# First head's query and key loads in halves at the head of the queue, constants on another queue, and that head's chunk products ahead of the next head's scores

### What does this kernel compute?

```python
def _attn_ref(q, k, v, lam):
    ...
    Dmask = np.where(rel >= 0, lam[:, None, None] ** rel[None, :, :], 0.0)
    ...
    for b in range(nb):
        sl = slice(b * block, (b + 1) * block)
        qb, kb, vb = (q[:, :, sl], k[:, :, sl], v[:, :, sl])
        intra = np.einsum('bhic,bhjc->bhij', qb, kb) * Dmask[None]
        intra = np.einsum('bhij,bhjd->bhid', intra, vb)
        inter = np.einsum('bhid,bhde->bhie', qb * lam_pow[None], kv_state)
        out[:, :, sl] = intra + inter
        rev_pow = lam[:, None, None] ** (block - 1 - pos[None, :, None])
        kb_dec = kb * rev_pow[None]
        kv_state = lam_block[None, :, None, None] * kv_state + np.einsum('bhsd,bhse->bhde', kb_dec, vb)
    return out.astype(np.float32)
```

### What does the change do?

`WARM` goes from 4 to 3. The first head's kT and qT are loaded as two halves of 384 positions each, first on SyncE's queue, with a semaphore for each half; `lamb` and `ex` go to ScalarE's queue, around `ident`. The scores of the first head wait for their half alone. The four products of `keep_warm` are gone. The first head's chunk products stand ahead of its state products and of the second head's scores; the other heads keep their order.

```diff
-WARM = 4
+WARM = 3
...
+        s_first = [sem(f"first_head_half_loaded_{i}") for i in range(2)]
...
+        def wait_qk(engine, h, half):
+
+            if h == 0:
+                engine.wait_ge(s_first[half], 32)
+            elif half == 0:
+                engine.wait_ge(s_qk[h % NI], loaded(h) - (32 if h % NI == 0 else 0))
+
...
         @block.sync
         def _(sp):
-            sp.dma_start(lamb[:, :], lam.partition_broadcast(L)).then_inc(s_lam, 16)
-            sp.dma_start(ex[:, :, :], expo).then_inc(s_ex, 16)
+            for half in range(2):
+                cols = slice(half * HALF, (half + 1) * HALF)
+                sp.dma_start(kTs[:, 0, cols], kT[0, :, cols]).then_inc(s_first[half], 16)
+                sp.dma_start(qTs[:, 0, cols], qT[0, :, cols]).then_inc(s_first[half], 16)
             for h in range(H):
...
-                sp.dma_start(kTs[:, i, :], kT[h]).then_inc(s_qk[i], 16)
+                if h:
+                    sp.dma_start(kTs[:, i, :], kT[h]).then_inc(s_qk[i], 16)
...
-                sp.dma_start(qTs[:, i, :], qT[h]).then_inc(s_qk[i], 16)
+                if h:
+                    sp.dma_start(qTs[:, i, :], qT[h]).then_inc(s_qk[i], 16)
...
             def decay_q(h):
-                pool.wait_ge(s_qk[h % NI], loaded(h))
+                wait_qk(pool, h, 0)
+                wait_qk(pool, h, 1)
...
+            act.dma_start(lamb[:, :], lam.partition_broadcast(L)).then_inc(s_lam, 16)
             act.dma_start(ident[:, :], idpad).then_inc(s_id, 16)
+            act.dma_start(ex[:, :, :], expo).then_inc(s_ex, 16)
...
             def scores(h):
-                pe.wait_ge(s_qk[h % NI], loaded(h))
                 for half in range(2):
+                    wait_qk(pe, h, half)
...
-            def keep_warm(n):
-
-                for _ in range(n):
-                    mm(bank[7][:, 0:L], ident[:, 64:64 + L], ident[:, 64:64 + L], start=True, stop=True)
-
...
             scores(0)
-            pe.wait_ge(s_id, 16)
-            state_products(0)
-            keep_warm(4)
...
-            for h in range(H):
-                if h + 1 < H:
-                    scores(h + 1)
-                else:
-                    pe.wait_ge(mask_done, 2 * H)
-                    mix_half(0, 0, range(4), 0)
-                if h:
-                    turn(h - 1)
+            def within_chunks(h):
                 for c in range(NC):
                     if c % NA == 0:
                         pe.wait_ge(mask_done, 2 * h + c // NA + 1)
...
+            pe.wait_ge(s_v[0], loaded(0) // 2)
+            within_chunks(0)
+            state_products(0)
+            pe.wait_ge(s_id, 16)
+            for h in range(H):
+                if h + 1 < H:
+                    scores(h + 1)
+                else:
+                    pe.wait_ge(mask_done, 2 * H)
+                    mix_half(0, 0, range(4), 0)
+                if h:
+                    turn(h - 1)
+                    within_chunks(h)
                 if h + 1 < H:
                     state_products(h + 1)
```

### Where does the old version spend its time?

How to read it: one execution, slowest core, us unless ns; L and a number is a source line. 1 busy time by engine, 2 the same in 40 slices (tenths; PEclk the granted TensorE clock), 3 DMA queues, 4 the chain that set the end, 5 groups by cost and what they waited for, 6 DMA issues and landing times.

```text
span 579.0 us, 9534 instructions
## 1 busy us (share of the span) xinstructions
PE 565.3 (98%) x3602; PEld 501.1 (87%) x3602; DVE 359.7 (62%) x634; ACT 253.2 (44%) x510; POOL 244.6 (42%) x241
## 2 busy tenths in 40 slices
PE   7999999999999999999989999999999999999997
PEld 6889887989898987899869978998888988989996
DVE  5676868676643895376969953769754643443333
ACT  2565434655544453334454533344453344344330
POOL 3342236366634453304767533047654333333311
PEclk9999999999999999999999999999999999999999
DMA  8980211422322120211112202111212122221142
GB/s 306 378 309 3 72 37 42 141 66 72 92 74 72 56 73 19 73 55 55 37 56 72 74 19 73 56 54 37 74 54 91 55 74 72 74 64 50 52 145 110
DMA packets 24157, 49.11 MB, mean 85 GB/s; under 512 B 2472, under 2 KB 3632, under 8 KB 24112
## 3 DMA queue, kind: packets, MB, share of 16 engines
q1 hardware_dynamic: 23520, 46.70, 23.8%
q0 software_dynamic: 448, 1.71, 1.0%
q10 hardware_dynamic: 144, 0.10, 0.1%
HBM read 45.35 MB, written 3.15 MB: 84 GB/s over the span
## 4 chain that ended last, share of the span: by engine, by line
PE 77%; DVE 16%; issue 3%; ACT 2%; DMA 1%; SPq 0%; DVEq 0%; ACTq 0%
PE banks L1095 12%; PE banks L1094 12%; PE banks L1093 12%; PE banks L1358 10%; PE banks L1360 9%; PE banks L1361 9%; DVE al L705 3%; PE banks L1172 2%; PE banks L1118 2%; PE banks L1181 2%; DVE u L875 2%; PE banks L1154 2%; DVE snap L992 1%; DVE h0l L778 1%; PE banks L1197 1%
## 5 line engine op out<-in xcount | busy, mean ns | idle before, releaser
L338 POOL TENSOR_TENSOR w2l<-raw,w2h 128x512 fp32r<-128x512 f32 x56 | 75.6, 1350 | 160.6 <-ACT w2h L453 160.6
L1358 PE MATMUL banks<-th,al 128*128 128x384 f32 x392 | 132.5, 338 | 1.2 <-DVE snap L992 0.4
L1360 PE MATMUL banks<-tl,ah 128*128 128x384 f32 x392 | 132.2, 337 | 0.0
L1361 PE MATMUL banks<-th,ah 128*128 128x384 f32 x392 | 132.0, 337 | 0.0
L453 ACT ACTIVATE snap<-banks 128x384 f32<-128x384 f32 x84 | 41.2, 491 | 137.0 <-PE banks L1361 129.8
L705 DVE TENSOR_TENSOR al<-raw,ah 128x512 fp32r<-128x512 f32 (+1 forms) x112 | 89.6, 820 | 5.0 <-ACT ah L453 3.9
L992 DVE TENSOR_TENSOR snap<-banks,snap 128x384 f32<-128x384 f32 x84 | 46.4, 552 | 65.9 <-PE banks L1361 65.5
L1358 PEld LDWEIGHTS banks<-th,al 128*128 128x128 f32 x392 | 73.6, 188 | 11.2 <-issue 3.1
L1360 PEld LDWEIGHTS banks<-tl,ah 128*128 128x128 f32 x392 | 73.5, 188 | 5.9
L1361 PEld LDWEIGHTS banks<-th,ah 128*128 128x128 f32 x392 | 73.6, 188 | 0.0
L338 POOL TENSOR_TENSOR raw<-raw 128x256 f32<-128x256 f32 x84 | 69.9, 848 | 2.2
(11 more groups left out here) (172 smaller groups left out, 890.6 us busy)
## 6 DMA issues: line engine op xcount, KB each, us to landing
raw<-w1b_dram SPq DMA_DIRECT2D x16, 512.0 KB, 3.2
raw<-w2b_dram SPq DMA_DIRECT2D x32, 256.0 KB, 3.0
raw<-w1a_dram SPq DMA_DIRECT2D x12, 512.0 KB, 3.2
raw<-w2a_dram SPq DMA_DIRECT2D x24, 256.0 KB, 3.2
kTs<-kT_dram SPq DMA_DIRECT2D x8, 384.0 KB, 6.0
qTs<-qT_dram SPq DMA_DIRECT2D x8, 384.0 KB, 7.0
kns<-kn_dram SPq DMA_DIRECT2D x8, 384.0 KB, 7.5
vns<-vn_dram SPq DMA_DIRECT2D x8, 384.0 KB, 5.4
```

What stands on the lines that cost most here:

```text
L338: return nc.gpsimd.tensor_tensor(o, i0, i1, ALU.subtract)
L1358: mm(o[:, 0:HALF], al[:, a, cols], th[b][:, t, k, :], start=start and k == 0, stop=False, skip_group_check=True)
L1360: mm(o[:, 0:HALF], ah[:, a, cols], tl[b][:, t, k, :], start=False, stop=False, skip_group_check=True)
L1361: last = mm(o[:, 0:HALF], ah[:, a, cols], th[b][:, t, k, :], start=False, stop=(k == 1), skip_group_check=True)
```

### How fast was the old version?

| | before |
|---|---|
| median of 3 runs | 580.08 us (579.68 to 580.78) |
| profiled execution, its own time | 580.83 us |
| its span | 579.0 us |
| TensorE matmul busy | 565.3 us, 98% of the span |
| VectorE / ScalarE / GpSimd busy | 359.7 / 253.2 / 244.6 us |
| chain that ended last | PE 77%, DVE 16%, issue 3%, ACT 2%, DMA 1% |
| 0 to 5 us: matmul busy, GB/s moved | 3.74 us, 135 |
| 5 to 10 us | 3.29 us, 381 |
| 10 to 15 us | 5.00 us, 411 |
| 15 to 20 us | 4.73 us, 412 |
| 40 to 60 us (20 us long) | 20.00 us, 27 |

### What did the forecast say?

Loads were taken to set the pace in the first 15 us. Scores 0.9 us earlier plus 1.46 us gave 2.4 us, less about 0.5 us waiting for vn; 1.6 us was taken: 578.5 us, range 577.5 to 579.9 us.

### Did it help?

Run time stayed within half a per cent, down by 0.19%.

| | before | after |
|---|---|---|
| median of 20 runs each | 580.62 us (579.58 to 582.22) | 579.22 us (578.90 to 580.64) |
| ratio, after to before | | 0.9981, 95% interval 0.9974 to 0.9989 |
| profiled execution, its own time | 580.83 us | 580.60 us |
| its span | 579.0 us | 578.8 us |
| TensorE matmul busy | 565.3 us | 563.9 us |

The kernel became faster by 0.19%, which is 1.1 us; the medians differ by 1.4 us. The profiled execution of after is not a usual one: it took 580.60 us, where 13 of the 20 took under 579.5 us. So its span shows only 0.2 us of the gain. This turned out to be the key to the case.

The account below looks back on a forecast made before the run.

Parts of the forecast that it names:

- Step 1: First 15 us: two issues fewer on SyncE's queue bring early loads, and the second head's scores, about 0.9 us sooner.
- Step 2: TensorE's start: identity products (1.09 us) go; first head's chunk products (1.46 us) move into load waits; second vn costs 0.5 us.
- Step 3: From the third head on: later loads have slack, so 1.6 to 1.9 us of gain should survive to the end.
- Step 4: From the third head on: TensorE is nearly full, so the start-up gain, taken as 1.6 us, lasts to the end.

### Why was the prediction right, and where its reasons were wrong?

The time was forecast at 578.5 us, a gain of 1.6 us, and came out at 579.22 us, a gain of 1.1 us by the ratio of 0.9981 (0.9974 to 0.9989). The range held and the direction was right. Most of the reasoning was not.

**The main cause.** The old kernel's TensorE stood still several times between 16 and 42 us for lack of instructions. They come in blocks over the same transfer engines as the data, and these are nearly full until about 38 us. TensorE goes on 2.2 to 2.5 us after a block's packet starts, and in the old kernel that packet starts 3.7 to 4.2 us after TensorE has begun the block before, against 1.3 us where the engines are free. Between the third and the seventh head's chunk products the old kernel's trace holds 1.76 us of such delay, and a usual execution of the new kernel none (its five heads are 5.39 to 5.40 us apart). That the full engines cause it is shown by cutting the loads of heads 3 to 7 to a sixth: the old kernel then took 579.24 us instead of 580.45 us, and its stops after 17 us were gone. With those light loads the new kernel took 579.01 us, so what the change gives apart from the stops is 0.2 us.

**Step 1: the loads gain a head start of 0.9 us.** Wrong. Moving two constants off SyncE's queue saved two issues, but splitting kT and qT added two, so the first head's kn was issued at 2.58 us in both kernels. The first transfers began a microsecond earlier but ran at 88 to 155 GB/s, and the stream was where it had been: the first vn released TensorE at 8.80 us (8.79 us before), the second qT released GpSimd at 10.71 us (10.62 us). The constants, now beside the large loads, paid: the identity took 4.8 us instead of 3.0, and the mask started at 7.56 us instead of the forecast 6 us (7.54 us before). The Trainium skill says in "DMA: Bandwidth & Descriptors", section "Queues, rings and completion order", that the queues of both issuing engines share the same transfer engines, which take turns between them; the trace agrees with the 4.8 us. The new loads alone, with the old order of TensorE, took 580.08 us against 580.40 us, ratio 0.9991 (0.9982 to 1.0): no gain of the median that can be told from none. What the new loads do bring lies in fewer stops (below), not in earlier arrivals.

**Step 2: the identity products and the moved chunk products free TensorE for 1.09 and 1.46 us.** The move itself went as forecast: the chunk products ran from 8.80 us in time that had been a wait, and the second head's state products waited for data, though for the scaled keys (0.27 us) and not for vn. The third head's scores could start at 14.69 us instead of 15.31 us, so 0.6 us of the forecast 1.9 us were there. The rest of the 1.46 us went into scores that began a little later (10.84 us, against 10.61), that wait, and product records that took longer than before. Fewer warm-up and identity products alone brought nothing (580.69 us, ratio 1.0003), since the second qT bounds them.

**Step 3: from the third head on the loads have slack, so the gain survives.** Wrong for the third head itself. In a usual execution of the changed kernel its qT released TensorE only at 15.57 us; in a long one (580.60 us) it came in time, and an instruction block was late by 0.86 us instead. This looks like one taking the other's place: in all five traces with the new loads, the new order and a block's packet under way at 12.8 to 13.5 us, TensorE waited for this qT until 15.6 to 15.8 us, and in the one with the packet at 14.2 us it didn't. That is seen side by side, not tested. Either way the third head's chunk products began at 17.92 or 18.11 us, against 18.14 us: 0.0 to 0.2 us of gain were left.

**Step 4: TensorE is nearly full behind that, so nothing changes there.** This is the step that hid the gain. The trace before showed 4.73, 4.70 and 4.33 us of matmul in the 5 us stretches from 15 to 30 us, and gaps named "issue", which I took for a constant. They vary from execution to execution, and come when TensorE's next block is fetched late. That the sum was near the truth is luck: of the forecast start-up gain of 1.6 us 0.0 to 0.2 us came, and stops that I hadn't counted were about as large as the rest.

**Which part of the change brings the stops down.** Both parts seem to, and why stays open. The count of runs under 579.5 us shows it best:

| kernel | median | ratio to before | runs under 579.5 us |
|---|---|---|---|
| before | 580.40 to 580.62 us | | 3 of 117 |
| new loads alone | 580.08 us | 0.9991 (0.9982 to 1.0) | 4 of 11 |
| new order, old loads, three warm-up products | 579.91 us | 0.9997 (0.9986 to 1.0008) | 4 of 12 |
| new order, old loads, four warm-up products | 579.35 us | 0.9984 (0.9973 to 0.9994) | 7 of 12 |
| the whole change | 579.22 us | 0.9981 (0.9974 to 0.9989) | 13 of 20 |

The kernel with the new loads and the old order also had even heads from 18.29 to 39.87 us in its trace.

It isn't where the blocks end: five added products left the new kernel at 579.03 us, and taking away warm-up and identity products alone left the old one at 580.69 us. Nor does it look as if TensorE had done more of its stream when it comes to the busy stretch. By 12 us it had started 141 products in the changed kernel's execution with stops and 146 in the one without, but 132 in the old kernel, which stopped, and 130 in the changed kernel with its token weights one head later, which didn't.

In the changed kernel's undisturbed traces the first block of the busy stretch was on its way at 12.8 to 13.5 us, against 14.2 us in the one with stops and in the old kernel; but the new loads alone had it at 14.3 us and still didn't stop until 40 us. So an early first block goes with fewer stops and isn't needed for them. Why the same kernel fetches it now at 12.8 and now at 14.2 us stays open, and so does whether a shallower queue of loads would help: a kernel with paced loads took 583.78 us because it starved TensorE of data (until 36.23 us).

### What carries over to other kernels?

An "issue" gap inside a run of alike products on the bounding engine, at a place that moves by a few products per repetition, was a late instruction block here: look for the packets of kind "instruction" and for full transfer engines. Such gaps vary between executions, so one profile may hold all or none of them; set the profiled execution's own time beside the median before you read a difference of a microsecond from its span. Here, where the transfer engines were full, moving small loads beside large ones and splitting large ones reordered arrivals and didn't bring the later ones in earlier. Count the issues that a split adds to a queue against those that are taken off it.

### What did the hardware show beyond what was expected?

- Instruction blocks of 16.6 KB occupy one transfer engine for about 0.92 us, and TensorE restarts 2.2 to 2.5 us after their packet starts. With full engines the packet started 3.7 to 4.2 us after TensorE had begun the block before, under light loads 1.3 us, and the stops were 0.2 to 1.3 us each; with the loads of the later heads cut to a sixth there was none after 17 us.
- TensorE ran the first head's 48 score records in 1.54 us or in 2.83 to 2.84 us, the slow pace with three and with four warm-up products, and the granted clock read 1.00 each time. The ratio of 1.84 is near that of its two levels, 2.4 and 1.2 GHz, but the column doesn't show the lower one. With the new loads it cost nothing that can be seen: the changed kernel with light loads took 578.96 us in an execution with the slow pace. With the old loads, in the kernel with the new order and three warm-up products, the first chunk products began only when these scores ended, at 9.30 us, so there it may have cost some tenths of a microsecond.
- The first head's kT and qT, issued 0.9 us earlier in halves, let the scores of the first half begin at 5.80 us, but those of the second at 6.90 us, where the whole head's had begun at 6.52 us: the first microseconds ran at 37 to 155 GB/s against 400 later.
